# Two sums of the first weights on GpSimd, and another order of loads, attention and first block

## What was changed

On SyncE, GpSimd, ScalarE, VectorE and TensorE the lists of attention and of block 0 get another order. Two of the four sums of the first weight group (S1 and S3) are made by GpSimd instead of VectorE. `recip` is split in two (`total`, the sum, and `recip`), `pair_forms` and `first_product` get arguments so that their parts can be listed singly, and one of the idle matmuls that stand ahead of the first transposes falls away. The arithmetic is the same. The lists of ScalarE and VectorE are cut below where they come to the end of block 0.

```diff
@@ -623,21 +623,21 @@
             landed_qk(1)
             load_v(0)
             landed_qk(2)
+            load_qk(3)
             load_a(0, (2, 3))
-            load_qk(3)
             landed_v(0)
+            load_qk(4)
+            landed_qk(3)
             load_v(1)
             landed_a(4)
+            load_qk(5)
+            landed_qk(4)
             load_v(2)
-            landed_qk(3)
-            load_qk(4)
             landed_v(1)
-            load_qk(5)
+            load_v(3)
+            landed_qk(5)
+            load_qk(6)
             landed_v(2)
-            load_v(3)
-            landed_qk(4)
-            load_qk(6)
-            landed_qk(5)
             load_qk(7)
             landed_v(3)
             load_v(4)
@@ -809,6 +809,15 @@
                 nc.gpsimd.tensor_tensor(xf_lo[:, c, k, :, :], src, xf_hi[:, c, k, :, :].bitcast(F32),
                                         ALU.subtract).then_inc(s_xf_lo, 1)
 
+            def first_sum(k):
+
+                if k == S1:
+                    pool.wait_ge(s_raw_a, 64)
+                    ins = nc.gpsimd.tensor_tensor(s_form[:, 0, :, :], raw_a[:, 2, :, :], raw_a[:, 3, :, :], ALU.add)
+                else:
+                    ins = nc.gpsimd.tensor_tensor(s_form[:, 2, :, :], raw_a[:, 0, :, :], raw_a[:, 2, :, :], ALU.subtract)
+                ins.then_inc(s_s, 1)
+
             def normalised(n):
                 pool.wait_ge(s_recip, n + 1)
                 if n > 1:
@@ -825,21 +834,23 @@
             normalised(0)
             normalised(1)
             normalised(2)
+            first_sum(S1)
+            first_sum(S3)
+            normalised(3)
             wa_low(0, A11)
             wa_low(0, A12)
-            normalised(3)
-            wa_low(0, S2)
             x_low(0, B11)
             normalised(4)
+            wa_low(0, S2)
             wa_low(0, S3)
-            wa_low(0, A22)
+            x_low(0, B21)
             normalised(5)
             normalised(6)
-            x_low(0, B21)
             normalised(7)
-            wa_low(0, S1)
             x_low(0, T3)
             x_low(0, T4)
+            wa_low(0, A22)
+            wa_low(0, S1)
             x_low(0, T1)
             x_low(0, B22)
             wa_low(0, S4)
@@ -967,8 +978,8 @@
                 src = x_blocks(c)[0].get(k, t_form[:, c, k, :, :])
                 nc.scalar.activation(xf_hi[:, c, k, :, :], src, ACT.Copy).then_inc(s_xf_hi, 1)
 
-            def first_product(t):
-                for u in range(2):
+            def first_product(t, units=(0, 1)):
+                for u in units:
                     act.wait_ge(s_m, products(t, M1, u))
                     if t > 0:
                         act.wait_ge(s_u, 6 * (t - 1) + u + 1)
@@ -1110,69 +1121,70 @@
             nc.scalar.activation(warm[:, :], ones[:, 0:1].bitcast(F32), ACT.Exp)
             exps(0)
             exps(1)
+            exps(2)
             pT_copy(0, 0)
             pT_copy(0, 1)
+            pT_copy(1, 0)
             wa_high(0, A11)
-            exps(2)
+            exps(3)
             att_out(0)
-            pT_copy(1, 0)
             pT_copy(1, 1)
+            pT_copy(2, 0)
             wa_high(0, A12)
-            wa_high(0, S2)
-            wa_high(0, S3)
-            exps(3)
+            pT_copy(2, 1)
             att_out(1)
             x_high(0, B11)
-            pT_copy(2, 0)
-            pT_copy(2, 1)
+            wa_high(0, S2)
             exps(4)
             att_out(2)
             pT_copy(3, 0)
             pT_copy(3, 1)
+            wa_high(0, S3)
             exps(5)
+            wa_high(0, A22)
             att_out(3)
-            wa_high(0, A22)
+            x_high(0, B21)
             pT_copy(4, 0)
             pT_copy(4, 1)
             exps(6)
+            first_product(0, [0])
             wa_high(0, S1)
-            x_high(0, B21)
+            exps(7)
             att_out(4)
+            first_product(0, [1])
             pT_copy(5, 0)
             pT_copy(5, 1)
-            exps(7)
             x_high(0, T2)
-            first_product(0)
+            pT_copy(6, 0)
             att_out(5)
-            pT_copy(6, 0)
+            pT_copy(6, 1)
             x_high(0, T3)
-            pT_copy(6, 1)
             x_high(0, T4)
-            wa_high(0, S4)
             att_out(6)
-            x_high(0, T1)
             pT_copy(7, 0)
             pT_copy(7, 1)
+            wb_high(0, 0)
...
@@ -1337,11 +1349,14 @@
                                         smax[:, n % 2, 0:2 * groups(n)].unsqueeze(2).to_broadcast(p_ap.shape),
                                         ALU.subtract).then_inc(s_less, 1)
 
-            def recip(n):
+            def total(n):
                 g = 2 * groups(n)
                 dve.wait_ge(s_exp, n + 1)
                 nc.vector.tensor_reduce(ssum[:, n % 2, 0:g], raw_prob[:, n % PROBS, 0:g, keys_of(n).start:KW + 1],
                                         AX.X, ALU.add).then_inc(s_sum, 1)
+
+            def recip(n):
+                g = 2 * groups(n)
                 dve.wait_ge(s_sum, n + 1)
                 if n > 1:
                     dve.wait_ge(s_prob, n - 1)
@@ -1396,12 +1411,7 @@
             def first_sum(k):
 
                 s1, s2, s3, s4 = (s_form[:, i, :, :] for i in range(4))
-                if k == S1:
-                    dve.wait_ge(s_raw_a, 64)
-                    nc.vector.tensor_tensor(s1, raw_a[:, 2, :, :], raw_a[:, 3, :, :], ALU.add).then_inc(s_s, 1)
-                elif k == S3:
-                    nc.vector.tensor_tensor(s3, raw_a[:, 0, :, :], raw_a[:, 2, :, :], ALU.subtract).then_inc(s_s, 1)
-                elif k == S2:
+                if k == S2:
                     dve.wait_ge(s_s, 1)
                     nc.vector.tensor_tensor(s2, s1, raw_a[:, 0, :, :], ALU.subtract).then_inc(s_s, 1)
                 else:
@@ -1431,7 +1441,7 @@
                 nc.vector.tensor_tensor(t_form[:, c, T1, pair, :], ps[:, OBANK + 1, 0:HT],
                                         x_blocks(c)[0][B11][:, pair, :], ALU.subtract).then_inc(s_t[c], 1)
 
-            def pair_forms(n):
+            def pair_forms(n, *which):
 
 
                 c, pair = divmod(n, PAIRS)
@@ -1441,7 +1451,7 @@
                     return tile.rearrange("p (m r) -> p m r", r=STRIDE)
 
                 dve.wait_ge(s_att, n + 1)
-                for k in (T2, T3, T4):
+                for k in which:
                     if k == T2:
                         dve.wait_ge(s_t[c], t_done(c, T1))
                         other = by_residue(t_form[:, c, T1, kt, :])
@@ -1679,68 +1689,78 @@
             scores_max(0)
             scores_less(0)
             scores_max(1)
+            total(0)
             scores_less(1)
+            scores_max(2)
             recip(0)
+            total(1)
+            scores_less(2)
             recip(1)
-            scores_max(2)
-            scores_less(2)
-            first_sum(S1)
-            first_sum(S3)
+            total(2)
             recip(2)
-            first_sum(S2)
-            pair_t1(0)
             scores_max(3)
             scores_less(3)
-            first_sum(S4)
+            total(3)
+            pair_t1(0)
             recip(3)
+            first_sum(S2)
+            scores_max(4)
             pair_t1(1)
-            scores_max(4)
             scores_less(4)
+            total(4)
+            recip(4)
             scores_max(5)
-            recip(4)
             scores_less(5)
+            total(5)
             scores_max(6)
             scores_less(6)
+            scores_max(7)
             recip(5)
-            scores_max(7)
+            scores_less(7)
+            total(6)
             recip(6)
             t_forms(0, T2)
-            scores_less(7)
+            total(7)
+            recip(7)
             pair_t1(4)
             t_forms(0, T4)
-            recip(7)
             t_forms(0, T3)
             pair_t1(5)
             x_low(0, T2)
-            pair_forms(6)
-            second_sum(0, 0)
+            first_sum(S4)
+            pair_forms(6, T2)
+            pair_forms(6, T3)
             c_block(0, C11, 0)
             c_block(0, C11, 1)
+            pair_forms(6, T4)
...
@@ -2215,39 +2235,39 @@
             scores(0)
             scores(1)
             scores(2, idle=5)
-            prob_transposes(0, 0, idle=5)
+            prob_transposes(0, 0, idle=4)
             prob_transposes(0, 1)
+            scores(3)
             prob_transposes(1, 0)
             outputs(0)
             prob_transposes(1, 1)
-            scores(3)
+            prob_transposes(2, 0)
+            scores(4)
+            prob_transposes(2, 1)
             outputs(1)
-            prob_transposes(2, 0)
-            prob_transposes(2, 1)
-            scores(4)
             scores(5)
             outputs(2)
             prob_transposes(3, 0)
             prob_transposes(3, 1)
+            outputs(3)
             scores(6)
-            outputs(3)
             prob_transposes(4, 0)
+            scores(7)
             prob_transposes(4, 1)
```

(54 more changed lines are left out.)

## The program it belongs to

```python
def _attn_ref(q, k, v):                        # q, k, v: (2, 8, 576, 64)
    scores = scale * np.matmul(q, k.transpose(0, 1, 3, 2))
    mask_local = (rel >= 0) & (rel < 32)                        # heads 0 to 3
    mask_strided = (rel >= 0) & (pos[None, :] % 32 == pos[:, None] % 32)   # heads 4 to 7
    scores = np.where(masks[None], scores, -1000000000.0)
    attn = np.exp(scores - np.max(scores, axis=-1, keepdims=True))
    attn = attn / (np.sum(attn, axis=-1, keepdims=True) + 1e-09)
    return np.matmul(attn, v)

def reference(...):
    x = attn_out.transpose(0, 2, 1, 3).reshape(1152, 512)
    h = np.maximum(x @ moe_w_in, 0.0)          # 512 x 2048
    x = h * h @ moe_w_out                      # 2048 x 512
    p = domain_probs / (domain_probs.sum(-1, keepdims=True) + 1e-09)
    for e in range(4):                         # w1 512 x 1024, w2 1024 x 512
        out += p[:, e:e + 1] * (np.maximum(x @ w1[e], 0.0) @ w2[e])
```

## Baseline

| | before |
|---|---|
| median of 3 runs, us | 607.88 (607.62 to 610.39) |
| the profiled execution's own time, us | 607.38 |
| its span, us | 605.6 |
| TensorE (PE) busy | 592.1 us, 98% |
| VectorE (DVE) busy | 479.7 us, 79% |
| ScalarE (ACT) busy | 353.1 us, 58% |
| GpSimd (POOL) busy | 225.6 us, 37% |
| granted TensorE clock | full in all 40 slices |

### Its profile

The page is one execution under the profiler, slowest core; times in us unless marked ns, Lnnn a source line. Parts: engine busy times, 40 slices in busy tenths (PEclk is TensorE's granted clock), DMA queues, the critical chain, the costliest instruction groups (busy, mean ns, idle before and its releaser), DMA issues.

```text
span 605.6 us, 12792 instructions
## 1 busy us (share of the span) xinstructions
PE 592.1 (98%) x4858; PEld 583.1 (96%) x4858; DVE 479.7 (79%) x814; ACT 353.1 (58%) x675; POOL 225.6 (37%) x181
## 2 busy tenths in 40 slices
PE   8899999999999989999999999999999999999996
PEld 6799999999999989999999999999999999999996
DVE  6787595746837898959987987987987987987795
ACT  2688373514523754466575676676676666667544
POOL 5697944550560746363203303303303303302000
PEclk9999999999999999999999999999999999999999
DMA  7853020220310211001102202202202202100005
GB/s 259 271 189 139 2 71 2 72 69 2 110 70 2 71 69 70 1 29 63 63 28 71 70 2 90 71 19 70 71 1 90 70 21 71 70 1 2 1 0 158
DMA packets 17500, 39.39 MB, mean 65 GB/s; under 512 B 2720, under 2 KB 2976, under 8 KB 17440
## 3 DMA queue, kind: packets, MB, share of 16 engines
q1 hardware_dynamic: 17360, 38.43, 18.8%
q10 hardware_dynamic: 80, 0.15, 0.1%
HBM read 36.19 MB, written 2.38 MB: 64 GB/s over the span
## 4 chain that ended last, share of the span: by engine, by line
PE 88%; DVE 6%; DMA 3%; issue 1%; SPq 1%; ACT 1%; ACTq 0%; DVEq 0%
PE ps L2039 29%; PE ps L2041 28%; PE ps L2040 28%; DMA k_buf<-in_k 3%; DVE fc_lo L1596 1%; PE ps L2027 1%; DVE h_raw L1590 1%; PE ps L1982 1%; PE ps L1995 1%; DVE acc L1635 1%; DVE acc L1623 1%; DVE acc L1655 1%; DVE t_form L1424 0%; DVE k_buf L1671 0%; PE ps L2207 0%
## 5 line engine op out<-in xcount | busy, mean ns | idle before, releaser
L2039 PE MATMUL ps<-xf_hi,wa_hi 128*128 128x288 f32 x672 | 199.8, 297 | 2.7 <-DVE xf_lo L1393 1.7
L2040 PE MATMUL ps<-xf_lo,wa_hi 128*128 128x288 f32 x672 | 198.2, 295 | 0.0
L2041 PE MATMUL ps<-xf_hi,wa_lo 128*128 128x288 f32 x672 | 197.7, 294 | 0.0
L2039 PE MATMUL ps<-fc_hi,wc_hi 128*128 128x288 f32 x448 | 132.9, 297 | 0.7 <-DVE ps L1655 0.5
L2040 PE MATMUL ps<-fc_lo,wc_hi 128*128 128x288 f32 x448 | 132.2, 295 | 0.0
L2041 PE MATMUL ps<-fc_hi,wc_lo 128*128 128x288 f32 x448 | 131.7, 294 | 0.0
L2039 PEld LDWEIGHTS ps<-xf_hi,wa_hi 128*128 128x128 f32 x672 | 125.9, 187 | 3.9 <-issue 3.4
L2041 PEld LDWEIGHTS ps<-xf_hi,wa_lo 128*128 128x128 f32 x672 | 126.5, 188 | 0.0
L2040 PEld LDWEIGHTS ps<-xf_lo,wa_hi 128*128 128x128 f32 x672 | 126.1, 188 | 0.0
L1596 DVE TENSOR_TENSOR fc_lo<-h_raw,fc_hi 128x576 fp32r<-128x576 f32 x112 | 84.7, 775 | 17.8 <-ACT fc_hi L1051 17.7
L2039 PEld LDWEIGHTS ps<-fc_hi,wc_hi 128*128 128x128 f32 x448 | 83.9, 187 | 1.4 <-issue 1.4
(11 more groups left out here) (126 smaller groups left out, 1013.9 us busy)
## 6 DMA issues: line engine op xcount, KB each, us to landing
raw_a<-in_wa SPq DMA_DIRECT2D x48, 256.0 KB, 3.6
raw_c<-in_wc SPq DMA_DIRECT2D x16, 512.0 KB, 4.1
raw_b<-in_wb SPq DMA_DIRECT2D x8, 512.0 KB, 5.1
q_buf<-in_q SPq DMA_DIRECT2D x8, 288.0 KB, 3.9
share<-shares_row SPq DMA_DIRECT2D x8, 288.0 KB, 3.1
result<-rows_out SPq DMA_DIRECT2D x12, 192.0 KB, 2.3
k_buf<-in_k SPq DMA_DIRECT2D x15, 144.0 KB, 3.7
v_loc<-in_v_near SPq DMA_DIRECT2D x4, 512.0 KB, 3.8
```

Of the source, the lines that this page charges most:

```text
L2039: nc.tensor.matmul(dst, a_hi, b_hi, start=first, stop=False, skip_group_check=True)
L2040: nc.tensor.matmul(dst, a_hi, b_lo, start=False, stop=False, skip_group_check=True)
L2041: return nc.tensor.matmul(dst, a_lo, b_hi, start=False, stop=last, skip_group_check=True)
```

## Timing with the edit

The edit hardly moved the run time (+0.28%).

The changed kernel takes 609.83 us, the median of 22 runs, where the kernel before takes 608.23 us beside it: a ratio of 1.0028 (95% interval 1.0019 to 1.0038), that is 1.2 to 2.3 us slower. The profiled execution took 610.06 us, with a span of 608.2 us. The mean granted clock of TensorE was 0.998 or above in 20 of the 22 runs, so a lower clock is not what makes the kernel slower.

The account below looks back on a forecast made before the run. TensorE was taken to bound the kernel nearly throughout, with gains only from the first 33 us: 2.3 + 0.6 + 0.3 less about 1.2 for new waits, 2.0 us, giving 605.9 us, between 604.5 and 608.1.

Parts of the forecast that it names:

- within 0.5%: Whole kernel: time within 0.5% of the kernel before, chance 0.73; faster by over 0.5% had 0.20, slower 0.07.
- the rest of the lists then moves forward as a whole: Behind the first 33 us: whatever shortens that stretch of TensorE reaches the end; 3.6 us at most, 2.0 us expected.
- small slack behind: Ahead of the second-layer products: last needed low part ended at 51.37 us, products began at 51.58 us.
- must come 2 us earlier too: VectorE and ScalarE, ahead of the second-layer products: both must also come 2 us earlier, because the slack is small.
- main term: First 33 us: q and k of pair 4 load some 3 us earlier, against TensorE's 2.3 us wait, partly lost to new waits.
- late first reciprocal: VectorE, maximum of pair 2 made first: first transposes about 1 us later, should be covered by the load wait.
- idle matmul that fell away: TensorE, first 33 us: one of five idle matmuls goes, 0.29 us, counted as 0.3 us gained.
- sums on GpSimd: Two sums moved to GpSimd fall into its idle time and relieve VectorE; no size of their own.
- strongest way to the other side: Late maximum, GpSimd sums and later v load delay first transposes and outputs; block 0 about 1 us later, 609 us; slower: 0.07.

## Looking back

### Why the prediction was wrong

The prediction was 605.9 us with a range of 604.5 to 608.1 us, and the most likely outcome "within 0.5%". The time was 609.83 us, slower by 0.28%: within the 0.5%, but outside the range and on the other side.

**Main cause.** The new order of the lists from the last pairs of attention to the end of block 0 costs TensorE about 2.6 us, and the earlier loads give back less. With these lists in the new order and everything ahead of them as before, the kernel took 1.0039 of the time before (1.0025 to 1.0054); with these lists as before and everything ahead of them new, 1.0004 (0.9988 to 1.0020). The 2.6 us are read from starts of TensorE's steps in the kernel before and in the changed one: the scores of pair 5, the first product M1, and the outputs of pairs 6 and 7; the first product with the second weights starts at 51.58 us before and at 54.01 us after.

Before:

```profile
25.48 1.31 PE L1982 MATMUL ps<-k_buf,q_buf 128*32 128x128 f32 x36
...
32.99 0.40 PE L2039 MATMUL ps<-xf_hi,wa_hi 128*128 128x288 f32 x1
...
40.80 0.91 PE L2027 MATMUL ps<-probT,v_str 64*64 64x54 f32 x44
...
44.14 0.91 PE L2027 MATMUL ps<-probT,v_str 64*64 64x54 f32 x44
```

After, with the outputs of pair 3 in the second line:

```profile
25.33 1.31 PE L2002 MATMUL ps<-k_buf,q_buf 128*32 128x128 f32 x36
...
29.14 0.91 PE L2047 MATMUL ps<-probT,v_str 64*64 64x54 f32 x44 [0.86 <-ACT probT L941]
...
33.94 0.38 PE L2059 MATMUL ps<-xf_hi,wa_hi 128*128 128x288 f32 x1
...
42.03 0.91 PE L2047 MATMUL ps<-probT,v_str 64*64 64x54 f32 x44 [0.18 <-issue]
...
46.17 0.91 PE L2047 MATMUL ps<-probT,v_str 64*64 64x54 f32 x44 [0.85 <-DVE t_form L1466]
```

Some 1.1 us lie between the end of the scores of pair 5 and M1 (6.20 us before, 7.30 us after): the outputs of pair 3 stand right behind the transposes of pair 3, without the scores of pair 6 between them, and TensorE waits 0.86 us for ScalarE's copies. With the old lists from the last pairs on behind the new loads this distance was 6.33 us, and with the new lists behind the old loads 7.39 us. The other 1.48 us lie between M1 and the first product with the second weights (18.59 us, then 20.07 us). Of these 0.28 us come up to the outputs of pair 6, which wait for a difference that VectorE takes from the outputs of pair 5 (T1). 0.80 us come from there to the outputs of pair 7, which wait for a difference of pair 6 (T4) that VectorE now takes behind two sums of C11, a quarter of the first product's result. 0.40 us come behind them, ahead of M3, the last of the seven products, which waits for the last of seven low parts that GpSimd makes in a row after 3.1 us of idling. With T4 and two of these low parts put back, the last two terms fell to nothing and to 0.08 us in the trace while the first rose to 0.78 us, and the kernel took 1.0014 (1.0001 to 1.0028).

**The step that failed: "the rest of the lists then moves forward as a whole".** The sum had terms for loads, for an idle matmul and for the first reciprocal, and none for the new order of the lists behind them, TensorE's own among them, though the diff showed it; what it put at nothing measured 2.6 us. In TensorE's old list something stood between a step on another engine and TensorE's use of it: the scores of pair 6 between the transposes and the outputs of pair 3, and the whole of M2 ahead of the outputs of pair 6. The new list took that cover away, wholly in the first place (1.1 us) and by half in the second (0.28 us). In two more places it was the other engine's list that now brings the step later, VectorE's for the outputs of pair 7 (0.80 us) and GpSimd's for M3 (0.40 us). The small slack behind, a last low part at 51.37 us for products that began at 51.58 us, was read rightly, but the answer to it (VectorE and ScalarE "must come 2 us earlier too") was left as a condition and got no price. In the changed kernel that low part ended 0.67 us before the products, which came late for the reasons above.

**The main term, 2.0 us from earlier loads, was too large.** The waits for q and k of pair 4 and for v of pair 1 did go, 2.9 us. But the scores of pair 5, which come behind both, ended only a little earlier. Where the scores of pair 0 took the short 1.3 us, they ended at 26.79 us before, and at 25.63 to 26.17 us in three kernels with the new loads and the late first reciprocal: 0.6 to 1.2 us earlier. Where the scores of pair 0 took 2.36 us, they ended at 26.65 us with the old loads and at 26.64 us in the changed kernel: no gain. The rest went into the first probabilities (1.5 us of waiting) and, where the start was quick, into q and k of pair 3 (1.1 us with T4 alone put back). The idle matmul that fell away, counted as 0.3 us, gave nothing either: the wait of 1.5 us stands right behind the idle matmuls. With nothing to 1.2 us gained and 2.6 us lost, the traces give 1.4 to 2.6 us slower; 1.2 to 2.3 us was measured.

**The late first reciprocal shows no loss in the time, as predicted, but no wait for loads covers it.** The prediction let the wait for q and k of pair 4 cover about 1 us of delay; that wait is gone, and the delay stands in the trace as the longest new wait, 1.5 us. With the reciprocal put back alone the kernel still took 1.0040 (1.0022 to 1.0057). The trace of that run, the quickest of its twelve, has M1 1.1 us earlier than the changed kernel, the timed runs show no gain; this stays open.

**The sums on GpSimd: right.** They ran from 19.55 us to 22.07 us, and the next probabilities on GpSimd then waited 0.71 us for VectorE's reciprocal, not for GpSimd. With the new loads in front of the old lists, where VectorE still makes the sums, the first weights landed 3 us later and TensorE waited 3.06 us (ratio 1.0036); whether moving the sums alone would have avoided that was not tested.

**The strongest way to the other side came near the time, 609 us, by luck.** It let block 0 finish about 1 us later because of the late maximum, the sums on GpSimd and a load of v pushed back. Block 0 did come later (its products with the second weights by 2.43 us), but the kernel with all three, and the old lists behind them, took 1.0004 of the time before.

Open is how the last 0.85 us of the stretch could be had back. With T4 on VectorE and two low parts on GpSimd put back it took 19.44 us, and 0.78 us of the difference to 18.59 us lay ahead of the outputs of pair 6, which waited for VectorE. With the outputs of pair 5 put back on TensorE too, that wait moved to these (0.69 us) and the stretch stayed at 19.44 us. Another order of VectorE's list was not tested, and the order of the outputs of pair 3 was never put back alone.

### What to carry to other kernels

When a diff reorders the list of the engine that bounds the kernel, look, for each pair of steps that it brings together, at what another engine must do between them, and give that latency a price: here a copy on ScalarE or a difference on VectorE cost 0.3 to 0.9 us each time nothing stood between. A load wait that is taken away need not be worth its length: here 2.9 us of waits went, and the scores behind them ended at most 1.2 us earlier, because other waits took their place. The two halves of a large reordering can be told apart by exchanging them. An idle stretch of GpSimd beside a busy VectorE is not free time: filling it made VectorE's difference take 1.82 us instead of 0.75 us.

### What the runs showed of the hardware that was not expected

**VectorE and GpSimd slow each other.** A difference of two SBUF tiles took VectorE 0.75 us beside an idle GpSimd and 1.82 us while GpSimd made differences of its own, which took 1.79 us instead of 1.30 us (the kernel with T4 and two low parts put back, and the changed kernel); the difference with an operand in PSUM stayed at 0.45 us beside a busy GpSimd. The Trainium skill, page "SBUF — State Buffer", section "Who interferes with whom", says that a VectorE instruction with two SBUF inputs contends with a GpSimd instruction that reads SBUF, and speaks of an exclusive lock. The trace agrees that they contend; it shows both engines longer.

**A pause in the middle of a group.** In the kernel with the new front and the old lists behind it, TensorE stopped within the outputs of pair 4 without a wait that the profile could name, and its granted clock was about half afterwards (0.51). TensorE's timeline, and then the windows of this kernel (us, busy time and count of PE, PEld, DVE, ACT and POOL, granted clock, DMA share, GB/s):

```profile
36.40 0.42 PE L2042 MATMUL ps<-probT,v_loc 64*64 64x32 f32 x4 [2.32 <-issue]
```

```profile
34.00:36.40 2.40, 0.08 (x5) 0.00 (x1) 1.69 (x3) 0.12 (x1) 2.40 (x3) 0.83 0.65 245
36.40:46.00 9.60, 9.60 (x111) 9.07 (x111) 4.10 (x7) 6.32 (x13) 5.04 (x4) 0.51 0.36 112
46.00:57.00 11.00, 10.96 (x158) 10.47 (x157) 8.34 (x27) 8.54 (x22) 9.58 (x8) 1.00 0.26 81
```

TensorE was busy for 14.0 of the 14 us ahead of the pause, then for 0.08 of 2.4 us; the clock that followed is 0.51, the lower of its two levels (1.2 of 2.4 GHz) for nearly 10 us. Another kernel, the one with the outputs of pair 5 put back too, shows the same with a pause of 1.45 us, in the outputs of pair 3, and a clock of 0.81 in the 9 us behind it. Of the twelve executions of the first kernel four had a mean granted clock of 0.990 to 0.996 and took 609.22 to 613.09 us; the other eight, at 0.998 or above, took 606.68 to 611.05 us. In the first kernel the DMA view of 33.9 to 36.5 us has one packet of an instruction queue:

```profile
q8 instruction: 1, 0.02, 2.3%
```

That TensorE waited for its next instructions behind the loads fits this, but was not tested. In the other kernel no such packet starts within the pause (29.4 to 31.0 us), the nearest one starts in the 2 us ahead of it; so the cause stays open. The Trainium skill, page "Runtime: NRT & Kernel Launch", section "Instruction fetch mechanics", says that instructions come in blocks of 16 KiB over a DMA queue while the engine works on the block before, and that this is mostly hidden. No run here shows whether it was hidden in these pauses.

**A load wait can be a reserve.** With the old order of loads and attention, an execution with the slow scores of pair 0 (2.36 us; new lists behind) had the scores of pair 5 done at 26.65 us, one with the quick scores (1.31 us; the kernel before) at 26.79 us: the waits for q and k, 2.3 us for pair 4 in the quick one and 0.5 us in the slow one, took up the late start. With the new order the changed kernel's slow start ended them at 26.64 us, and the quick one of its variant with T4 put back at 25.72 us.
